# Linear attention, gated layer and routed experts on one core: a second set of buffers for the first tiles, other rooms for incoming weights, logit columns in the first group

**Profile.** One profiled execution on the slowest core, in us unless ns is written; L12 is line 12 of the kernel. 1 busy time (PEld: TensorE's weight loads), 2 busy tenths in 40 slices (PEclk: granted clock), 3 DMA queues, 4 the chain that ended last, 5 costly groups with the idle time before them and its releaser, 6 DMA issues.

```text
span 866.4 us, 20325 instructions
## 1 busy us (share of the span) xinstructions
PE 835.3 (96%) x7442; PEld 789.6 (91%) x7443; DVE 448.5 (52%) x1057; ACT 297.5 (34%) x610; POOL 415.4 (48%) x446
## 2 busy tenths in 40 slices
PE   5999899999999999999999999989999999999995
PEld 5899899999999999999999999978999999989995
DVE  7579555455455455355455451485267277267100
ACT  1134322322232232232232233514444544444442
POOL 4346245435436436426427413254566566466444
PEclk8599999999999999999999999999999999999999
DMA  9643413203202302302302200236345344344110
GB/s 281 219 125 123 132 35 97 68 29 87 85 28 85 86 26 79 95 20 85 95 19 86 88 20 10 74 128 178 96 140 161 100 146 147 107 155 142 45 36 29
DMA packets 78420, 82.02 MB, mean 95 GB/s; under 512 B 5816, under 2 KB 75648, under 8 KB 78352
## 3 DMA queue, kind: packets, MB, share of 16 engines
q1 hardware_dynamic: 65200, 60.29, 23.2%
q10 hardware_dynamic: 9216, 9.55, 3.8%
q0 software_dynamic: 3936, 11.23, 3.5%
HBM read 69.83 MB, written 12.01 MB: 94 GB/s over the span
## 4 chain that ended last, share of the span: by engine, by line
PE 93%; DVE 4%; issue 1%; POOL 1%; DMA 0%; ACT 0%; SPq 0%; POOLq 0%; ACTq 0%; DVEq 0%
PE ps L1340 34%; PE ps L1361 18%; PE ps L1443 14%; PE ps L1428 13%; PE ps L1451 3%; PE ps L1286 2%; PE ps L1263 2%; PE ps L1383 2%; PE ps L1294 1%; PE ps L1270 1%; PE ps L1300 1%; PE ps L1408 1%; DVE weights L1125 1%; PE ps L1310 1%; DMA w_col<-in_w 0%
## 5 line engine op out<-in xcount | busy, mean ns | idle before, releaser
L1340 PE MATMUL ps<-x_groups,weights 128*128 128x384 f32 x1728 | 319.5, 341 | 0.2 <-DVE weights L1125 0.2
L1340 PEld LDWEIGHTS ps<-x_groups,weights 128*128 128x128 f32 x1728 | 301.1, 190 | 2.6 <-issue 0.5
L614 POOL TENSOR_TENSOR hT<-gate,hT 128x384 fp32r<-128x384 f32 x96 | 104.5, 1091 | 144.7 <-ACT hT L743 144.7
L1361 PE MATMUL ps<-weights,hT 128*128 128x392 f32 x864 | 160.6, 344 | 0.0
L1361 PEld LDWEIGHTS ps<-weights,hT 128*128 128x128 f32 x864 | 152.6, 188 | 0.4
L1443 PE MATMUL ps<-weights,hT 128*128 x672 | 124.2, 339 | 1.7 <-ACT h_f L851 1.7
L1428 PE MATMUL ps<-weights,x_groups 128*128 (+1 forms) x504 | 122.8, 397 | 1.2 <-issue 1.2
L1082 DVE TENSOR_TENSOR gate<-ps,gate 128x384 f32<-128x384 f32 x96 | 53.5, 557 | 126.3 <-PE ps L1340 119.7
L1443 PEld LDWEIGHTS ps<-weights,hT 128*128 128x128 f32 x672 | 115.9, 188 | 1.9 <-issue 1.9
L1428 PEld LDWEIGHTS ps<-weights,x_groups 128*128 128x128 f32 x504 | 92.6, 188 | 20.4 <-issue 1.7
L1068 DVE CAST weights<-staged 128x768 fp32r<-128x768 f32 x56 | 49.0, 874 | 93.1 <-PE ps L1428 54.8
(11 more groups left out here) (179 smaller groups left out, 970.7 us busy)
## 6 DMA issues: line engine op xcount, KB each, us to landing
staged<-in_moe_w SPq DMA_DIRECT2D x60, 384.0 KB
r_in<-routed ACTq DMA_DIRECT2D x30, 192.5 KB
rk_raw<-in_rt SPq DMA_DIRECT2D x21, 256.0 KB, 3.6
rk_raw<-in_kt SPq DMA_DIRECT2D x21, 256.0 KB, 4.1
r_in<-in_r SPq DMA_DIRECT2D x21, 192.0 KB, 2.4
k_in<-in_k SPq DMA_DIRECT2D x21, 192.0 KB, 2.5
v_in<-in_v SPq DMA_DIRECT2D x21, 192.0 KB, 2.3
A_room<-in_v_swap SPq DMA_DIRECT2D x21, 96.0 KB, 2.7
```

The costliest lines, as they stand in the source:

```text
L614: g.tensor_tensor(hT_lo[:, f, :], gate[:, f % 2, :], hT_hi[:, f, :].bitcast(F32), ALU.subtract).then_inc(hlo_ready, 1)
L1340: ins = te.matmul(ps[:, bank[f % 2], 0:GT], wt[:, c, fs], x[:, half, c, :], start=(c == 0 and m == 0), stop=(c == KC - 1 and m == 2))
L1361: ins = te.matmul(ps[:, BX2[i], 0:XW], h[:, f, ts], wt[:, f, :], start=(f == 0 and m == 0), stop=(f == FC - 1 and m == 2))
```

**Starting point.**

| | before |
|---|---|
| median of 3 runs | 866.97 us (865.52 to 870.53) |
| profiled execution, its own time | 868.17 us |
| its span | 866.4 us |
| TensorE matmul busy | 835.3 us (96%) |
| VectorE busy | 448.5 us (52%) |
| ScalarE busy | 297.5 us (34%) |
| GpSimd busy | 415.4 us (48%) |
| DMA | 82.02 MB, mean 95 GB/s |

**Computes.**

```python
# r, k, v: (4, 8, 768, 48); w, u: (8, 48); all float32
for t in range(S):
    cur = einsum('bhd,bhe->bhde', u * k[t], v[t])
    y[t] = einsum('bhd,bhde->bhe', r[t], state + cur)
    state = w * state + einsum('bhd,bhe->bhde', k[t], v[t])
x = y.transpose(0, 2, 1, 3).reshape(3072, 384)
x = (sigmoid(x @ w_gate) * (x @ w_val)) @ w_out          # hidden width 1536
# top-1 routing to 8 experts
logits = normalized(x) @ normalized(expert_emb).T / tau
e = argmax(logits); g = softmax(logits)[e]
out = g * (relu(x @ w1[e]) @ w2[e])                      # hidden width 1024
```

**Change tried.**

- Tile 1 gets buffers (`second`) and PSUM banks of its own, so the stages of tiles 0, 1 and 2 are interleaved on every engine; a buffer now waits for the tile that `freed_by` names.
- Gate, value and output pieces land where their low parts will stand (`weights_room`), and each has its own semaphore; only the six pieces of the transposed w_out (`t`) share rooms.
- Low parts are divided: 12 for VectorE, 6 for GpSimd, among them those of the first two pieces.
- The embeddings' norm goes behind the three tiles, with the squares and the scaling on ScalarE; their transposition goes to hidden step 1, the logit columns to hidden steps 2, 3, 4, 7, 8 and 9 of the first group (`LOGITS_AT`).
- w comes laid out by the host as one contiguous transfer that waits for nothing; the values and all of tile 2 are fetched from SyncE's queue, the rest from ScalarE's.

```diff
-    PIECES = [("g", 0, "s0"), ("v", 0, "s1"), ("t", 0, "l0"), ("t", 1, "l1"), ("t", 2, "l2"), ("t", 3, "x0"),
-              ("t", 4, "x1"), ("t", 5, "x2"), ("g", 1, "h"), ("v", 1, "l3"), ("g", 2, "l4"), ("v", 2, "l5"),
-              ("g", 3, "s0"), ("v", 3, "s1"), ("v", 4, "l3"), ("g", 4, "h"), ("g", 5, "l4"), ("v", 5, "l5"),
-              ("o", 0, "s0"), ("o", 1, "s1"), ("o", 2, "h"), ("o", 3, "s0"), ("o", 4, "s1"), ("o", 5, "h")]
-    ROOM_OF = {(kind, j): room for kind, j, room in PIECES}
-    HI_SEQ = [("g", 0), ("v", 0), ("g", 1), ("v", 1), ("g", 2), ("v", 2), ("g", 3), ("v", 3), ("v", 4), ("g", 4),
-              ("o", 0), ("o", 1), ("g", 5), ("v", 5), ("o", 2), ("o", 3), ("o", 4), ("o", 5)]
-    LO_SEQ = [("g", 0), ("v", 0), ("g", 1), ("v", 1), ("g", 2), ("v", 2), ("g", 3), ("v", 3), ("v", 4), ("g", 4),
-              ("g", 5), ("v", 5)]
-    HI_AT = {0: "g2 v2", 2: "g3", 3: "v3 v4", 4: "g4", 5: "o0 o1", 6: "g5 v5", 7: "o2", 9: "o3 o4", 10: "o5"}
-    LO_AT = {0: "g1 v1", 1: "g2 v2", 3: "g3", 4: "v3 v4", 5: "g4", 7: "g5 v5"}
-    LO_O_AT = {8: "o0 o1 o2", 11: "o3 o4 o5"}
-    PRE, SPLIT = len(HI_SEQ), len(LO_SEQ)
-    RING = 8
-    assert PRE == NWO + 2 * NWG and SPLIT == 2 * NWG and EPC % 2 == 0
+    HI_SEQ = [(kind, j) for j in range(6) for kind in "gv"] + [("o", j) for j in range(6)]
+    HI_AT = {1: "g3", 2: "v3", 3: "g4", 4: "v4", 5: "g5", 6: "v5", 7: "o0", 8: "o1 o2", 9: "o3", 10: "o4 o5"}
+    DVE_LO_AT = {0: "g1 v1", 1: "g2", 3: "g3", 4: "g4", 7: "g5", 8: "o0", 9: "o2", 11: "o3 o4 o5"}
+    POOL_LO_AT = {0: "g0 v0", 2: "v2", 4: "v3", 6: "v4", 8: "v5", 10: "o1"}
+    LOGITS_AT = {2: 0, 3: 1, 4: 2, 7: 3, 8: 4, 9: 5}
 
     def pieces_at(table, f):
         return [(name[0], int(name[1:])) for name in table.get(f, "").split()]
+
+    def in_order(table):
+        return [name for f in sorted(table) for name in pieces_at(table, f)]
+
+    LO_DVE, LO_POOL = in_order(DVE_LO_AT), in_order(POOL_LO_AT)
+    PRE, SPLIT = len(HI_SEQ), len(LO_DVE)
+    RING = 4
+    assert PRE == NWO + 2 * NWG and sorted(LO_DVE + LO_POOL) == sorted(HI_SEQ) and EPC % 2 == 0
...
+        second = {}
+        at = O_OL
+        for name, n, width in (("rT", PAIRS, P), ("kT", PAIRS, P), ("k_tok", H, HP), ("A", H, HP), ("bonus", H, D),
+                               ("Z_mid", PAIRS, D)):
+            second[name] = weights_room[:, at:at + n * width].rearrange("p (n w) -> p n w", n=n)
+            at += n * width
...
+        def rooms_of(T):
+
+            return second if T == 1 else dict(rT=rT, kT=kT, k_tok=k_tok, A=A, bonus=bonus, Z_mid=Z_mid)
+
+        def banks_of(T):
+
+            return (0, 1, 2) if T == 1 else (BA, BB, BC)
+
+        def freed_by(T):
+
+            return T if T >= TPG else T - 1
...
-            w_pairs = w.rearrange("(q two) d -> two d q", two=2)
-            sp.wait_ge(consts, 1)
-            for two in range(2):
-                sp.dma_start(w_col[HP * two:HP * two + D, :], w_pairs[two],
-                             allow_slow_non_contiguous=True).then_inc(w_in, 16)
+            sp.dma_start(w_col[:, :], w).then_inc(w_in, 16)
+            fetch_v(sp, 0, 0, waits=False)
+            sp.dma_start(u_tok[:, :, :].rearrange("p h d -> p (h d)"),
+                         u.rearrange("h d -> (h d)").partition_broadcast(P)).then_inc(small_in, 16)
+            fetch_v(sp, 0, 1, waits=False)
             sp.dma_start(enc[:, :], emb).then_inc(small_in, 16)
             sp.dma_start(tiny[0:E, 0:1], tau.partition_broadcast(E)).then_inc(small_in, 16)
-            sp.dma_start(u_tok[:, :, :].rearrange("p h d -> p (h d)"),
-                         u.rearrange("h d -> (h d)").partition_broadcast(P)).then_inc(small_in, 16)
-
-            def load_pieces(pieces):
-                for kind, j, _ in pieces:
-                    src, raw, _, _ = piece(kind, j)
-                    if tenant_before(kind, j) is not None:
-                        sp.wait_ge(*consumed(*tenant_before(kind, j)))
-                    sp.dma_start(raw, src).then_inc(landed(kind, j)[0], 16)
-
-            load_pieces(PIECES[:14])
+            fetch(sp, 0, 2, waits=False)
+            fetch_v(sp, 0, 2, waits=False)
+
+            def load_pieces(names):
+                for name in names.split():
+                    kind, j = name[0], int(name[1:])
+                    if kind == "t":
+                        src, raw, (landed, _) = turned_piece(j)
+                        if j >= 3:
+                            sp.wait_ge(wo_logit, 2 * (j - 2))
+                    else:
+                        src, raw, _, _ = piece(kind, j)
+                        landed = arrived[kind, j]
+                        if name == "o0":
+                            sp.wait_ge(y_turned, 2)
+                    sp.dma_start(raw, src).then_inc(landed, 16)
...
+            load_pieces("g0 v0 g1 v1 g2 v2")
             fetch(sp, 0, 3)
             fetch_v(sp, 0, 3)
-            load_pieces(PIECES[14:18])
+            load_pieces("t0 t1 t2 g3 v3 g4 v4 g5 v5")
             fetch(sp, 0, 4)
-            load_pieces(PIECES[18:19])
+            load_pieces("o0 o1 t3")
             fetch_v(sp, 0, 4)
-            load_pieces(PIECES[19:20])
+            load_pieces("t4 t5 o2 o3")
             fetch(sp, 0, 5)
-            load_pieces(PIECES[20:23])
+            load_pieces("o4 o5")
             fetch_v(sp, 0, 5)
...
+            def make_lo(kind, j):
+                _, raw, hi, lo = piece(kind, j)
+                pool.wait_ge(piece_hi, HI_SEQ.index((kind, j)) + 1)
+                g.tensor_tensor(lo, raw, hi.bitcast(F32), ALU.subtract).then_inc(piece_done_pool, 1)
...
-            for i in range(TPG):
-                for stage in range(STAGES):
-                    attention(0, i, i, stage)
-                if i == 0:
-
-                    pool.wait_ge(consts, 14)
-                    for q in range(2):
-                        at = E * REG + q * HP
-                        pool.dma_start(routed[at:at + HP, :], row[q * HP:(q + 1) * HP, 0, :]).then_inc(scattered[q], 16)
...
+            token_keys(0)
+            token_keys(1)
+            bonus_parts(0)
+            attention(0, 0, 0, 2)
+            bonus_parts(1)
+            token_keys(2)
+            attention(0, 1, 1, 2)
+            bonus_parts(2)
+            attention(0, 2, 2, 2)
+            for kind, j in pieces_at(POOL_LO_AT, 0):
+                make_lo(kind, j)
+            pool.wait_ge(en_squares, 1)
+            g.tensor_tensor(tiny[0:E, 5:6], tiny[0:E, 1:2], one_half[0:E, :], ALU.pow).then_inc(en_norm, 1)
...
-            for c in range(TPG):
+            for c in range(2):
                 fetch(act, 0, c, waits=False)
-                fetch_v(act, 0, c, waits=False)
-
+
+            act.wait_ge(small_in, 48)
+            s_.activation(x2[0:E, 0:DM], enc[:, :], ACT.Square, accum_out=tiny[0:E, 1:2]).then_inc(en_squares, 1)
             act.wait_ge(consts, 12)
             s_.activation(probs[:, 0:1], one_half[:, :], ACT.Sigmoid)
-            make_hi("g", 0)
-            make_hi("v", 0)
-            for i in range(TPG):
+            for i, pair in enumerate(("g0 v0", "g1 v1", "g2 v2")):
+                for name in pair.split():
+                    make_hi(name[0], int(name[1:]))
                 attention(0, i, i, 3, 0)
-            make_hi("g", 1)
-            make_hi("v", 1)
+            act.wait_ge(en_scale, 1)
+            s_.activation(enc[:, :], enc[:, :], ACT.Copy, scale=tiny[0:E, 4:5]).then_inc(en_ready, 1)
...
-            for i in range(TPG):
-                if i:
-                    make_lo("gv"[i - 1], 0)
-                    sum_bonus(i)
-                attention(0, i, i, 1, 0)
-                if i == 0:
-                    sum_bonus(0)
-                if i + 1 < TPG:
-                    scale_k(0, i + 1)
-                if i == 0:
-                    scale_embeddings()
-                attention(0, i, i, 2, 0)
-                if i + 1 < TPG:
-                    scale_r(0, i + 1)
-                attention(0, i, i, 3, 0)
-                if i == 0:
-                    dve.wait_ge(en_t, 1)
-                    ve.tensor_copy(enT[:, :, :], ps[:, BX, 0:KC * E].rearrange("p (c e) -> p c e", c=KC)).then_inc(enT_ready, 1)
-
-            dve.wait_ge(wo_logit, FC)
-            lg = ps[:, BX, 0:FC * E].rearrange("p (c e) -> p c e", c=FC)
-            oh, ol = (weights[:, o:o + FC * XW].rearrange("p (c n) -> p c n", c=FC)[:, :, DM:XW] for o in (O_OH, O_OL))
-            link(ve.tensor_copy(oh, lg))
-            ve.tensor_tensor(ol, lg, oh.bitcast(F32), ALU.subtract).then_inc(weights_ready, 1)
+                ve.tensor_tensor(lo, raw, hi.bitcast(F32), ALU.subtract).then_inc(piece_done, 1)
+
+            attention(0, 0, 0, 1, 0)
+            sum_bonus(0)
+            attention(0, 1, 1, 1, 0)
+            attention(0, 0, 0, 2, 0)
+            attention(0, 2, 2, 0, 0)
+            sum_bonus(1)
+            attention(0, 0, 0, 3, 0)
+            attention(0, 2, 2, 1, 0)
+            attention(0, 1, 1, 2, 0)
```

(157 more changed lines are left out.)

58 lines of the change are left out of this document (26 added, 32 removed).

**Predicted.** TensorE, busy 96% of the span, was taken to bound the kernel, so the first projection's start counts: 13.3 - 4 + 1.5 = 10.8 us off 866.97 gives 856 us, range 851 to 862 (faster by over 0.5%: 0.90).

**Effect.** New time over old: 0.9879, so faster.

| | before | after |
|---|---|---|
| median | 867.89 us (865.52 to 870.53, 4 runs) | 858.18 us (856.26 to 858.55, 4 runs) |
| ratio | | 0.9879, 95% interval 0.9864 to 0.9894 |
| profiled execution, its span | 868.17 us, 866.4 us | 858.52 us, 856.8 us |
| first hidden step starts | 42.35 us | 35.55 us |
| first projection starts | 97.27 us | 88.65 us |

A forecast was written before the change was run, and what follows sets the result against it.

The forecast's parts named there:

- The start of the first hidden step: Ahead of the first hidden step: interleaving the three tiles starts it at about 29 us instead of 42.35, 13.3 us earlier.
- 2 us of waits: GpSimd ahead of the first hidden step: idle time left beside about 13 us of products and 4 us of low parts.
- That GpSimd's chain bounds the start: Ahead of the first hidden step: GpSimd's operations, from 10.3 us on, are what is left and end at about 29 us.
- The table load, 1.5 us: Start-up: the table load, now contiguous and waiting for nothing, saves an estimated 1.5 of its 3.52 us.
- stand between the stages: Ahead of the first hidden step: the embedding norm and 8 us of logit columns (144 matmuls) lie between the tiles' stages.
- The logit columns in the group, said to cost 4 us: Inside the first group: the 144 logit matmuls at full clock cost about half of 8 us, so 4 us come back.
- The clock, "no change": At the first hidden step: the clock is low before and after the change (5.42 against 3.36 us).
- VectorE's relief, 1.5 us: Inside the first group: four low parts moved to GpSimd relieve VectorE, busy 10.72 of 12.20 us; gain 1.5 us.
- The fear that GpSimd slows VectorE: First group: GpSimd's low parts (over 3 us each) and slowed VectorE hold TensorE; gain gone, 867 us; within 0.5% 0.07.
- The first term: The stretch ahead of the first hidden step: 13.3 us earlier.
- the other two: Inside the first group: logit columns cost 4 us, VectorE's relief gains 1.5 us.

**Why the prediction was right in its time, and wrong in most of its terms.**

The forecast of 856 us, 1.2% faster, was met by 858.18 us, a ratio of 0.9879 (0.9864 to 0.9894). Its frame held: TensorE bounds the kernel behind the first projection, that projection starts 8.6 us earlier (88.65 instead of 97.27 us), and the rest keeps it (768.2 against 769.1 us of span). Two causes of the measured gain are shown by undoing them. The main one is the overlap of the first three tiles: undone alone, the kernel took 863.0 instead of 858.2 us, and the first hidden step came 3.2 us later (part of that may be ScalarE's order, which was kept and suits the overlap). The other is the low parts that went from VectorE to GpSimd: with five of them put back the kernel took 860.7 us, with 2.9 us more between the first hidden step and the first projection. A third part, 3.6 us of earlier start that is there without the overlap, is at least as large by the trace and stays open: no single removal that was tried gave it.

- *The start of the first hidden step: said 29 us, 13.3 us earlier; it was 35.55 us, 6.8 us earlier.* The step that failed is the one that allowed GpSimd "2 us of waits". Its twelve products were 11.5 us (said 13) and its two low parts 3.59 us (said 4), starting at 10.14 us (said 10.3). What remained, its waits, was 9.75 us: 3.71 for tile 1's keys from memory, 0.67, 1.69 and 3.68 for VectorE's sums. The last two are VectorE and TensorE in turn, taking three tiles in a fixed order: an overlap of three chains of dependent short operations still waits at each hand-over. That GpSimd's chain bounds the start was nearly right: its last low part ended at 35.03 us, and tile 2's last copy, for which the step waited, at 35.45.
- *The table load, 1.5 us: no worth shown.* Undone in the changed kernel it gave 857.2 us, since VectorE's wait for tile 1's keys (3.80 us) took up the later tables; put alone into the old one it gave 868.15 us beside 867.29. In the old one GpSimd started 1.9 us earlier, but tile 0's last stage stayed at 22.02 us, because ScalarE issued 18 transfers until 19.13 us and then loaded its table and made two high parts. Behind that copy stood the embeddings' transposition, for which TensorE then waited 2.97 us. The prediction never looked at ScalarE, whose busy share is 34%: issuing isn't counted as busy. The change also took this limit away, since ScalarE issues 8 transfers and is through at 7.1 us.
- *The norm and 8 us of logit columns "stand between the stages": true in the order, worth little alone.* Without the norm the old kernel's first hidden step came at 42.07 instead of 42.35 us: ScalarE again, and 1.47 us of waiting for the copied embeddings. With a third of the logit matmuls it came at 42.53, for they had run while tiles 1 and 2 waited for VectorE and GpSimd. What the change takes away together, ScalarE's 10 transfers and the wait for the embeddings ahead of tile 1's scores, is a likely source of the 3.6 us; that is argued from the traces, and no run shows it.
- *The logit columns in the group, said to cost 4 us: too much.* They took 4.87 us at full clock, more than said, but leaving out two thirds of them moved the first projection by 0.8 us only (1.6 us from the first hidden step on), since GpSimd's low parts then ended last. All of them cost an estimated 1 to 2.5 us.
- *The clock, "no change": wrong.* The first hidden step took 3.25 us instead of 5.42, at a granted clock of 1.00 instead of 0.50. Twelve added matmuls whose result nothing reads held it up: without them the step took 5.23 us at 0.50. Of the 2.0 us, 0.6 were left at the first projection (860.3 us in all). They aren't always enough: with two more transfers at the start TensorE waited 1.29 us right ahead of the step, and the step began at 0.50 although they ran. The Trainium skill, TensorE: Matmul & The Clock Gate, Part 1, has the clock at one of two levels by how busy TensorE was; the trace shows the two levels, but the kernel before stayed at 0.50 from 23 to 36 us although TensorE was busy there for 12.28 of 13 us, with short matmuls, and rose only inside the first hidden step. The measurement decides: a busy row alone does not promise the full clock.
- *VectorE's relief, 1.5 us: the mechanism held, its size was 2.9 us.* Five low parts moved inside the group, not four, and 1.6 of the 2.9 us are a hidden step at the half clock, behind a wait for VectorE. The fear that GpSimd slows VectorE was real but did not decide: VectorE's low part of 768 columns takes 0.95 us alone and up to 1.82 beside GpSimd, and GpSimd's takes 1.81 to 2.55 us, not over 3. The Trainium skill, SBUF — State Buffer, Who interferes with whom, has the two share one pair of ports as an exclusive lock; the traces fit it: a product of 0.35 us on VectorE took 0.97 us beside GpSimd's products of 1.00 us and 1.77 us beside its low part of 1.8 us, more than sharing by halves would give.

So 13.3 - 4 + 1.5 = 10.8 us was forecast and 6.8 + 1.8 = 8.6 us came at the first projection (9.7 us by the medians), of which the 1.8 us is what the group took less although the logit columns had moved into it (53.10 against 54.92 us). The first term was 6.5 us too high, and the other two, said to cost 2.5 us and giving 1.8, made up 4.3 us of that. The time was right by this balance, and that is luck: no term had its forecast size.

**What to carry to other kernels.**

Before crediting the removal of an operation from the start-up path, read the timeline of every engine that takes part in it, those that only issue transfers included: here three removals of 2 to 5 us each gave nothing, one at a time. Two met an engine with a low busy share and a wait for its copy at the same point, and the third had filled waits. An overlap of a few short dependent chains is best sized by its hand-overs, not by the busiest engine's sum. And where a bounding engine runs at two clock levels, a few filler matmuls just ahead of its long work can pay (0.6 to 2 us here), as long as they stand where it waits anyway. Undoing one part of a tuned kernel also prices what was tuned around it: read in the trace what else now waits.

**What the runs showed of the hardware.**

- ScalarE's issue of a transfer took about 0.5 us for the first six, and up to 3.98 us once more than a dozen were issued (kernel before with the new table load).
- TensorE stood still inside a run of equal matmuls, waiting on nothing that the profile shows, for 1.24 us in the kernel after and 2.10 us with the old table load, both while the DMA engines moved about 300 to 360 GB/s. Its cause was not tried. It makes most of the scatter in the start: with the standstill inside tile 2's state taken off, the starts of the six kernels with interleaved tiles lie between 33.6 and 34.3 us (an estimate).
- 0.79 MB more at the head of a start-up that moves over 300 GB/s delayed nothing that mattered: in the kernel after, the DMA engines had room from 5 to 8 us (108 to 222 GB/s).
